# Attention's output accumulators moved by 128 columns in PSUM, with products of 128 and 448 columns instead of 256 and 320

**Profiler page.** How to read it: one execution, slowest core, us unless ns; L and a number is a source line. 1 busy time by engine, 2 the same in 40 slices (tenths; PEclk the granted TensorE clock), 3 DMA queues, 4 the chain that set the end, 5 groups by cost and what they waited for, 6 DMA issues and landing times.

```text
span 1032.5 us, 21266 instructions
## 1 busy us (share of the span) xinstructions
PE 1003.7 (97%) x6670; PEld 964.7 (93%) x6670; DVE 734.4 (71%) x1478; ACT 639.2 (62%) x1433; POOL 615.8 (60%) x574
## 2 busy tenths in 40 slices
PE   7999999998899999999999999989999999999998
PEld 5888888887799999999999999989999999999998
DVE  6998998998977555465598777785446577776654
ACT  5888888897655443444466566566645577645443
POOL 6778778898676899888953222396849640051000
PEclk9999999999999999999999999999999999999999
DMA  6222322320113657467797766435577988688864
GB/s 176 66 53 61 71 49 58 71 49 2 49 62 118 216 205 270 167 230 252 234 315 250 230 193 190 140 123 204 175 266 254 345 288 298 195 260 278 257 185 154
DMA packets 182162, 182.16 MB, mean 176 GB/s; under 512 B 72256, under 2 KB 175552, under 8 KB 181440
## 3 DMA queue, kind: packets, MB, share of 16 engines
q1 hardware_dynamic: 181024, 180.88, 55.4%
q10 hardware_dynamic: 1056, 0.26, 0.1%
HBM read 110.24 MB, written 70.84 MB: 175 GB/s over the span
## 4 chain that ended last, share of the span: by engine, by line
PE 75%; DVE 9%; issue 4%; POOL 4%; DMA 4%; SPq 1%; ACT 1%; DVEq 0%; POOLq 0%; ACTq 0%
PE psum L931 23%; PE psum L933 22%; PE psum L932 22%; PE psum L966 3%; PE psum L996 3%; DVE pT_l L1347 3%; PE psum L907 2%; DMA hid<-v_ring 1%; DVE prob L1356 1%; DVE xop L1437 1%; POOL v_ring L2302 1%; DVE hh L1442 1%; POOL wop L2133 1%; DMA hs<-hid 1%; DMA wst<-in_moe_w_val_dram 1%
## 5 line engine op out<-in xcount | busy, mean ns | idle before, releaser
L931 PE MATMUL psum<-xop,wop 128*128 128x384 f32 x840 | 281.8, 335 | 9.1 <-ACT u L1938 4.1
L933 PE MATMUL psum<-xop,wop 128*128 128x384 f32 x840 | 281.4, 335 | 0.0
L932 PE MATMUL psum<-xop,wop 128*128 128x384 f32 x840 | 281.2, 335 | 0.0
L931 PEld LDWEIGHTS psum<-xop,wop 128*128 128x128 f32 x840 | 158.2, 188 | 10.7 <-issue 4.7
L1442 DVE TENSOR_TENSOR hh<-hs,hh 128x384 fp32r<-128x384 f32 x196 | 120.4, 627 | 59.3 <-ACT hh L1880 59.0
L932 PEld LDWEIGHTS psum<-xop,wop 128*128 128x128 f32 x840 | 158.1, 188 | 0.0
L933 PEld LDWEIGHTS psum<-xop,wop 128*128 128x128 f32 x840 | 158.1, 188 | 0.0
L1880 ACT CAST hh<-hs 128x384 fp32r<-128x384 f32 x196 | 99.7, 513 | 83.5 <-PE psum L933 66.1
L932 PE MATMUL psum<-w3l,hh 128*128 128x256 f32 x504 | 142.6, 283 | 0.0
L931 PE MATMUL psum<-w3h,hh 128*128 128x256 f32 x504 | 142.6, 283 | 0.0
L933 PE MATMUL psum<-w3h,hh 128*128 128x256 f32 x504 | 142.6, 283 | 0.0
(11 more groups left out here) (218 smaller groups left out, 2409.1 us busy)
## 6 DMA issues: line engine op xcount, KB each, us to landing
hid<-v_ring SPq DMA_DIRECT2D x219, 192.0 KB, 3.3
hs<-hid SPq DMA_DIRECT2D x196, 192.0 KB, 2.8
hs_more<-hid SPq DMA_DIRECT2D x98, 192.0 KB, 2.7
hid<-tail_tiles SPq DMA_DIRECT2D x34, 192.0 KB, 3.7
wst<-in_moe_w_in_dram SPq DMA_DIRECT2D x20, 256.0 KB, 3.9
q_in<-in_q_dram SPq DMA_DIRECT2D x32, 128.0 KB, 2.4
v_in<-in_v_dram SPq DMA_DIRECT2D x32, 128.0 KB, 2.3
w<-w_sums SPq DMA_DIRECT2D x4, 1024.0 KB, 6.8
```

What stands on the lines that cost most here:

```text
L931: nc.tensor.matmul(dst, ah, bh, start=start, stop=False, skip_group_check=True)
L932: nc.tensor.matmul(dst, ah, bl, start=False, stop=False, skip_group_check=True)
L933: return nc.tensor.matmul(dst, al, bh, start=False, stop=stop, skip_group_check=True)
```

**Timings so far.**

| | before |
|---|---|
| time, median of 3 runs | 1036.88 us (1034.76 to 1038.84) |
| profiled execution | 1034.29 us, span 1032.5 us |
| TensorE busy | 1003.7 us (97%), 6670 products |
| VectorE busy | 734.4 us (71%) |
| ScalarE busy | 639.2 us (62%) |
| GpSimd busy | 615.8 us (60%) |
| granted TensorE clock, mean | 0.996 |
| 90 to 120 us: TensorE / VectorE / ScalarE / GpSimd busy | 29.54 / 27.00 / 26.09 / 24.16 us |
| 90 to 120 us: products, granted clock | 232, 1.00 |

**Computes.**

```python
B, H, S, D = 4, 8, 576, 64
scores = where(causal, -1e9, q @ k.T / sqrt(D))
a = exp(scores - max); a /= a.sum(-1) + 1e-9
local = a @ v
q_p = phi(q)                       # max(x, 0) + exp(min(x, 0)) in effect
mem_out = (q_p @ M_prev) / (q_p @ z_prev + 1e-6)
x = g * mem_out + (1 - g) * local  # g = sigmoid(beta), by head
x = x.transpose(0, 2, 1, 3).reshape(B * S, H * D)         # 2304 x 512
x = (silu(x @ w_gate) * (x @ w_val)) @ w_out               # d_ff 1536
h = x @ w_in                                               # d_ff 2048
out = (h * sigmoid(1.702 * h)) @ w_out2
```

**Modification.**

`o_acc` begins at column 384 of bank 6. The first half is now 128 columns (the rest of bank 6), the second 448 (bank 7). For key tile 0 and for the memory part there are still two triples, of 128 and 448 columns. For key tile 1 only the second half is left: one triple of 448 instead of one of 128 and one of 320. Key tiles 2, 3 and the last one have the same products as before (320, 192 and 64 columns). The last product into the first half is now that of key tile 0 of the second head, and the `stop` flag goes with it. A pair has 39 of these products instead of 45; the sum of their columns is the same.

```diff
-        o_acc = psum[:, 6 * BANK + 256:6 * BANK + 256 + S]
+        o_acc = psum[:, 6 * BANK + 384:6 * BANK + 384 + S]
...
-            halves = ((0, 256), (256, S))
+            halves = ((0, P), (P, S))
...
             def value_part(m, h, j):
...
                 for a, b in halves:
                     a = max(a, j * P)
                     if a >= b:
                         continue
                     at = j * KT_W + a
                     three(o_acc[:, a:b], v_h[:, j, h, :], v_l[:, j, h, :],
                           pT_h[:, h, at:at + b - a], pT_l[:, h, at:at + b - a],
-                          False, h == 1 and b == 256 and j == 1)
+                          False, h == 1 and b == P)
```

**After the run.** About level: a run takes 0.34% more time than it did.

| | before | after |
|---|---|---|
| median | 1034.83 us (12 runs, 1032.13 to 1038.84) | 1038.21 us (12 runs, 1036.04 to 1042.4) |
| ratio | | 1.0034, 95% interval 1.0019 to 1.0048 |
| profiled execution, span | 1034.29 us, 1032.5 us | 1036.04 us, 1034.2 us |
| products of TensorE | 6670 | 6574 |
| start of the first feed-forward product | 264.41 us | 268.61 us |

The account below looks back on a forecast made before the run. The prediction took TensorE's work ahead of the scores of query tiles 1 and 0, then VectorE's gapless chain, as the bound: 1036.9 + 6.8 (15 pairs at 0.45 us) gives about 1044; predicted 1043.5 us, between 1038.5 and 1046.5.

Parts of the forecast that it names:

- A product of 128 columns costs as much as one of 256, and 448 columns cost about 366 ns: TensorE's attention products: 128 columns last 275 ns against 281 for 256; 448 about 366 ns, so each part grows 150 ns.
- The saving at key tile 1 is swallowed by a wait for VectorE: Key tile 1 gets about 0.4 us shorter, but TensorE then only waits longer for VectorE's fifth low part before key tile 2.
- VectorE's chain starts with the scores of query tile 1 and has no slack, so that all three grown parts count, 0.45 us a pair: Memory part and both key-tile-0 parts lie ahead of the scores VectorE waits for; their growth counts fully, 0.45 us a pair.
- works without a gap up to the fifth low part: VectorE, after waiting 0.69 us for the scores, was said to run without pause until that part ends at 111.76 us.
- All 15 pairs lose alike: Attention loop: each of 15 overlapped pairs was to lose 0.45 us, 6.8 us in all.
- The base: Time of the kernel before from which the forecast started: 1036.9 us, to which 6.8 us were added.
- next to nothing: Loss expected from the last pair, which has no scores beside it; no figure given.

**Why the direction was right and the size twice too large.**

The main cause of the measured outcome: the memory part and key tile 0 of the first head each take 0.14 us longer in 128 and 448 columns than in 256 and 320. Both lie on the path that sets the length of a pair, from key tile 3 of one pair to the scores of query tile 2 of the next (7.46 us before, 7.74 us after). From the second memory part to the sixteenth this made 212.73 us into 216.02 us, 3.29 us more. The median time rose by 3.4 us, with an interval of 2.0 to 5.0 us. The growth of the pairs is shown by the traces; that it is the whole of the rise is likely by its size, but not shown.

- **A product of 128 columns costs as much as one of 256, and 448 columns cost about 366 ns.** Right. 448 columns took 365 ns, and the three parts that are cut into 128 and 448 columns grew by 0.14, 0.14 and 0.15 us, where 0.15 us each had been forecast.
- **The saving at key tile 1 is swallowed by a wait for VectorE.** Right. With key tile 1's 448 columns cut again into 128 and 320, the changed kernel kept its pair of 15.46 us. With these 128-column products left out altogether, the kernel before kept its 15.17 us, and TensorE waited 0.69 us before key tile 2.
- **VectorE's chain starts with the scores of query tile 1 and has no slack, so that all three grown parts count, 0.45 us a pair.** This step failed. The pair grew by 0.28 us. Three products of 128 columns (0.34 us) put ahead of the scores of query tile 1 left the pair at 15.18 us; the same three ahead of the scores of query tile 2 made it 15.49 us. With one or three of them where key tile 0 of the second head grows, ahead of the transposes of k, it was 15.19 and 15.18 us. So the growth at key tile 0 of the second head is hidden.
- **What hides it.** The prediction said of VectorE that it "works without a gap up to the fifth low part", from rows that show no idle time. One of those instructions, a row sum of two elements per partition, lasted 0.58 us, against 0.15 us for the same form elsewhere in the pair. It reads both inputs from SBUF. In the steady loop (its first nine steps) of all nine traces it ends within 0.02 us of the end of GpSimd's second scaling of the probabilities, and lasts 0.26 to 0.61 us according to when it starts. GpSimd's scalings in turn start 3.30 to 3.32 us behind the scores of query tile 2 in all nine; what releases them is the first row scale, and that follows the maxima of these scores. So from the scores of query tile 2 on the end of the pair is fixed, and a delay that comes between only shortens the row sum: it lasted 0.45 us in the changed kernel. Moved behind the next maxima, it lasted 0.26 us and the pair fell to 15.00 us.
- **How far that reading carries.** The Trainium skill, "SBUF — State Buffer", section "Who interferes with whom", says that a VectorE instruction with two SBUF inputs contends with a GpSimd instruction that reads SBUF, because its second input comes through an interface that both share. By that rule, the trace agrees for the scalings, and in both directions: a scaling of 128 columns took 0.94 us when it started during a VectorE instruction with two SBUF inputs, and 0.37 us right behind it. It does not agree for the first group's row sum, which also has two SBUF inputs and took 0.16 us in the middle of GpSimd's clip of q at zero (1.81 us), which reads SBUF too. There the measurement decides: not every such GpSimd instruction holds VectorE. What makes the difference is open, and no run moved an input out of SBUF, so what is shown is that the scaling holds the row sum, not by which port.
- **A first explanation, by ScalarE's exponentials, fell.** With three products ahead of the transposes of k the second exponential of query tile 2 came 0.21 us later (3.20 instead of 2.99 us after the scores), and the pair did not follow.
- **All 15 pairs lose alike.** Also wrong, and smaller. The last five steps of the loop, in which GpSimd and ScalarE also prepare weights, grew by 0.07, 0.09, 0.21, 0.28 and 0.09 us. Nine steps of 0.28 us and these five give the 3.29 us. Why these five grow less was not tested.
- **The base.** The forecast of 1043.5 us started from a median of 1036.9 us over three runs; over twelve runs the kernel before has 1034.83 us. That is 2 us of the distance between 1043.5 and the measured 1038.2 us, and the rest is the loss that was put too high.

What the profiles don't settle is the part outside the loop. The first feed-forward product starts 4.2 us later (264.41 and 268.61 us): 0.33 us of it arise ahead of the second memory part, 3.29 us in the loop, and 0.58 us from the sixteenth memory part on (10.41 us before, 10.99 us after), where the prediction put next to nothing. This last stretch is no clean measure: it took 10.40 us in one kernel with extra products inside the loop, and 11.25 to 11.30 us in three others, although all have the last pair of the kernel before. The profiled span is only 1.7 us longer. Among other things, TensorE's clock was at its lower level in different places. Before, the granted clock was 0.66 from 275 to 280 us, a stretch that begins in an idle time of TensorE of 3.14 us. After, it was 0.74 from 265 to 270 us and 0.91 from 270 to 275 us. From 275 to 280 us it was 1.00, and the idle time there was 1.54 us.

```profile
275.00:280.00 5.00, 3.88 (x13) 3.91 (x14) 4.14 (x7) 3.21 (x6) 0.97 (x1) 0.66 0.11 39
```

```profile
265.00:270.00 5.00, 4.09 (x19) 3.83 (x20) 4.96 (x8) 3.15 (x5) 0.61 (x2) 0.74 0.61 191
270.00:275.00 5.00, 5.00 (x28) 5.00 (x28) 5.00 (x3) 4.00 (x6) 4.92 (x3) 0.91 0.05 18
```

These are the busy times by stretch, before and then after (stretch, length, TensorE, its weight loads, VectorE, ScalarE, GpSimd, granted clock, DMA share, GB/s). How much of the 2.5 us that this profile gives back comes from the clock was not measured. Three kernels with a loop only 0.2 to 0.7 us longer than that of the kernel before (key tile 1's 128-column products left out, or three extra products in one of the two places that hide them) still had medians 2 to 4 us above it, so effects of this size arise outside the loop; one with a single extra product had none. Some of the spread goes with TensorE's clock: the changed kernel's four runs with a mean granted clock of 0.990 to 0.993 took 1038.4 to 1042.4 us, its five with 0.997 or 0.998 took 1036.0 to 1039.3 us.

**What to carry to other kernels.**

When products have a floor (here about 0.11 us from start to start up to 256 columns), cut columns so that no piece is far below it, and do it first where the product lies on the path; six products fewer elsewhere bought nothing. An engine without idle time in the timeline is not yet a rigid chain: compare each instruction's time with that of its form elsewhere, since a wait can hide inside it. Ask for each piece of added work between which two fixed points it falls, and test it with a few dummy products on either side of a suspected point.

**What the runs showed of the hardware.**

- A row sum of VectorE with both inputs in SBUF and two elements per partition took 0.15 us alone and, in the steady loop, up to 0.61 us beside GpSimd's scaling of SBUF data. The time shows as its own duration (0.58 us before), not as idle time.
- In the middle of GpSimd's clip of q at zero (1.81 us, also read from SBUF) a row sum of three elements took 0.16 us.
- GpSimd's scaling of 128 columns took 0.94 us when it started during a VectorE instruction with two SBUF inputs (0.83 us), and ended 0.24 us behind it; the next one took 0.37 us.
- VectorE's low parts (128x512, one input in PSUM and one in SBUF) took 0.67 us in both traces while GpSimd ran the same scaling.
- Steps from start to start of TensorE's fp32r products with 128-row operands, in the steady loop (granted clock 1.00): 0.11 us for 64, 128, 192 and 256 columns, 0.15 us for 320, 0.20 us for 448, 0.24 us for 512.
